# Four token tiles' products with the first factor on four column quarters of the array

### Which function is being tuned?

```python
attn = softmax(masked(q @ k.T / 8))        # 4 batches, 8 heads, 576 tokens, 64 wide; 4 heads local, 4 strided
x = (attn @ v) as (batch, 576, 512)
h = x.transpose(0, 2, 1) @ U @ V           # U is 576x32, the first factor; V is 32x576
u = x + h.transpose(0, 2, 1)
x = u + relu(u @ w1) @ w2                  # 512 -> 2048 -> 512
# then: Fourier mixing along tokens and channels, layer norm, and a second such MLP
```

### What was edited?

`project` lays U once, not three times, and puts the product of the j-th tile of a half into rows 32j to 32j+31 of a new bank, so that four tiles stand on four column quarters of the array; a fifth and sixth add to the first two quarters. DVE copies the whole bank to SBUF (`take_parts`), and one more product with a matrix of stacked identities (`gather`) adds the four parts and lays the sum three times. The spread's output gets a bank of its own. To make room for it, the scores have one pair of banks in place of two. The split, the spread and the adding come one step later, and the strided half's `project` is cut in two steps.

```diff
-        ux = [att2.take("u_loc_sb", [P, NL, 3 * RANK], f32), att2.take("u_str_sb", [P, NS, 3 * RANK], f32)]
+        ux = [att2.take("u_loc_sb", [P, NL, RANK], f32), att2.take("u_str_sb", [P, NS, RANK], f32)]
...
-        pair_bank = [ctx.enter_context(nc.psum_tensor(f"pair_bank{i}", [P, 2, 512], f32)) for i in range(2)]
...
-        xt_bank, o_bank, mix_bank, pt_bank = bank[4:]
+        pair_bank = ctx.enter_context(nc.psum_tensor("pair_bank", [P, 2, 512], f32))
...
+        g_bank, xt_bank, o_bank, h_bank, pt_bank = bank[3:]
...
+            def take_parts(mb, h):
+
+                dve.wait_ge(s_g, 2 * mb + h + 1)
+                if mb or h:
+                    dve.wait_ge(s_whole, 2 * mb + h)
+                nc.vector.tensor_copy(parts[:], g_bank[:, 0:2 * P]).then_inc(s_parts, 1)
+
             def mix_split(mb, h):
 
-                dve.wait_ge(s_g, 2 * mb + h + 1)
-                nc.vector.tensor_copy(mix[:], mix_bank[0:3 * RANK, 0:2 * P]).then_inc(s_gh, 1)
+                dve.wait_ge(s_whole, 2 * mb + h + 1)
+                if mb or h:
+                    dve.wait_ge(s_h, CH * mb + CT * h)
+                nc.vector.tensor_copy(mix[:], g_bank[0:3 * RANK, 0:2 * P]).then_inc(s_gh, 1)
...
                 if prev and n in (0, 5):
-                    mix_split(b - 1, n // 5)
+                    take_parts(b - 1, n // 5)
+                if prev and n in (1, 6):
+                    mix_split(b - 1, n // 6)
                 if cur:
                     mask_scores(n, b)
...
             weight_low(1)
+            mix_split(BATCH - 1, 1)
             weight_low(2)
...
             def scores(n, b):
                 g, r, k, h = NQ * b + n, rows_of(n), keys_of(n), int(n >= NL)
-                dst = pair_bank[g % 2]
-                if g >= 2:
-                    pe.wait_ge(s_masked, g - 1)
+                dst = pair_bank
+                if g:
+                    pe.wait_ge(s_masked, g)
...
                 for m in tiles:
-                    r = rows_of(m)
+                    r, j = rows_of(m), (m - first) % 4
                     pe.wait_ge(s_xn, NQ * mb + m + 1)
-                    ins = mm(mix_bank[0:3 * RANK, 0:2 * P], ux[h][0:r, m - NL * h, :],
+                    ins = mm(g_bank[RANK * j:RANK * j + RANK, 0:2 * P], ux[h][0:r, m - NL * h, :],
                              xn[h][0:r, m - NL * h, :, :].rearrange("p h d -> p (h d)"),
-                             start=(m == first), stop=(m == last))
+                             start=(m - first < 4), stop=(m == last or m - first >= 1 and m + 4 > last))
...
+            def gather(mb, h):
+
+                pe.wait_ge(s_parts, 2 * mb + h + 1)
+                mm(g_bank[0:3 * RANK, 0:2 * P], stack, parts[:], start=True, stop=True).then_inc(s_whole, 1)
...
                 if prev and n in (0, 5):
-                    spread(b - 1, n - n // 5)
+                    gather(b - 1, n // 5)
+                if prev and n in (1, 6):
+                    spread(b - 1, n - 1 - n // 6)
+                if prev and n == 3:
+                    project(b - 1, 1, range(NL, NL + 4))
                 if prev and n == 4:
-                    project(b - 1, 1, range(NL, NQ))
+                    project(b - 1, 1, range(NL + 4, NQ))
...
             hidden(0)
+            gather(BATCH - 1, 1)
             for s in range(STEPS):
```

More of the change, by code:

```diff
@@ L143, in program @@
         wraw = core.take("wraw", [P, RING, 512], f32)
-        ident = core.take("ident", [P, P], f32)
+        consts = core.take("consts", [P, P + 3 * RANK], f32)
+        ident, stack = consts[:, 0:P], consts[:, P:P + 3 * RANK]
         side_at = core.at
@@ L169, in program @@
         xt = [att2.take("xt_loc", [P, 2, SEQ], f32), att2.take("xt_str", [P, 2, SEQ], f32)]
+        parts = att2.take("parts", [P, 2 * P], f32)
         mix = att2.take("mix", [3 * RANK, 2 * P], f32r)
@@ L195, in program @@
         lnw = dft.take("lnw", [TT, 4, 2 * GROUPS], f32)
-        pair_bank = [ctx.enter_context(nc.psum_tensor(f"pair_bank{i}", [P, 2, 512], f32)) for i in range(2)]
-        bank = [pair_bank[i // 2][:, i % 2, :] for i in range(4)]
-        bank += [ctx.enter_context(nc.psum_tensor(f"bank{i}", [P, 512], f32)) for i in range(4, 8)]
-        xt_bank, o_bank, mix_bank, pt_bank = bank[4:]
+        pair_bank = ctx.enter_context(nc.psum_tensor("pair_bank", [P, 2, 512], f32))
+        bank = [pair_bank[:, i, :] for i in range(2)]
+        bank += [ctx.enter_context(nc.psum_tensor(f"bank{i}", [P, 512], f32)) for i in range(2, 8)]
+        g_bank, xt_bank, o_bank, h_bank, pt_bank = bank[3:]
         hid_bank, out_bank, side_bank = (bank[0], bank[1]), (bank[2], bank[3], bank[7]), (bank[4], bank[5], bank[6])
@@ L214, in program @@
         s_xt, s_xt_sb = sem("s_xt"), sem("s_xt_sb")
-        s_g, s_gh, s_mix, s_h, s_u = sem("s_g"), sem("s_gh"), sem("s_mix"), sem("s_h"), sem("s_u")
+        s_g, s_parts, s_whole, s_gh = sem("s_g"), sem("s_parts"), sem("s_whole"), sem("s_gh")
+        s_mix, s_h, s_u = sem("s_mix"), sem("s_h"), sem("s_u")
         s_wload = [sem(f"s_wload{i}") for i in range(RING)]
@@ L636, in _ @@
             nc.scalar.dma_start(masks_sb[:], masks).then_inc(s_const, 16)
-            nc.scalar.dma_start(ident[:], eye).then_inc(s_const, 16)
+            nc.scalar.dma_start(consts[:], eye).then_inc(s_const, 16)
             for b in range(BATCH):
@@ L730, in mask_scores @@
                     ins = nc.vector.tensor_tensor_reduce(
-                        out=probs[0:r, g % 4, k * i:k * i + k], in0=pair_bank[g % 2][0:r, i // 2, c:c + k],
+                        out=probs[0:r, g % 4, k * i:k * i + k], in0=pair_bank[0:r, i // 2, c:c + k],
                         in1=masks_sb[0:r, kind, 0:k], scale=-SCALE, scalar=3.0e38, op0=ALU.add, op1=ALU.min,
@@ L734, in mask_scores @@
                 ins.then_inc(s_masked, 1)
+            def take_parts(mb, h):
[3 more added lines that the diff above has]
+                nc.vector.tensor_copy(parts[:], g_bank[:, 0:2 * P]).then_inc(s_parts, 1)
             def mix_split(mb, h):
-                dve.wait_ge(s_g, 2 * mb + h + 1)
-                nc.vector.tensor_copy(mix[:], mix_bank[0:3 * RANK, 0:2 * P]).then_inc(s_gh, 1)
+                dve.wait_ge(s_whole, 2 * mb + h + 1)
+                if mb or h:
+                    dve.wait_ge(s_h, CH * mb + CT * h)
+                nc.vector.tensor_copy(mix[:], g_bank[0:3 * RANK, 0:2 * P]).then_inc(s_gh, 1)
                 dve.wait_ge(s_gh, 2 * mb + h + 1)
                 lo = slice(2 * RANK, 3 * RANK)
-                nc.vector.tensor_tensor(mix[lo, :], mix_bank[lo, 0:2 * P], mix[lo, :].bitcast(f32),
+                nc.vector.tensor_tensor(mix[lo, :], g_bank[lo, 0:2 * P], mix[lo, :].bitcast(f32),
                                         ALU.subtract).then_inc(s_mix, 1)
@@ L751, in add_u @@
                 if i % 2 == 0:
-                    nc.vector.tensor_tensor(acts[:, c, mb, 0:HALF], mix_bank[:, 0:HALF], x[:, 0:HALF],
+                    nc.vector.tensor_tensor(acts[:, c, mb, 0:HALF], h_bank[:, 0:HALF], x[:, 0:HALF],
                                             ALU.add).then_inc(s_u, 1)
                 else:
-                    nc.vector.tensor_tensor(acts[:, c, mb, HALF:HALF + 1], mix_bank[:, 0:1],
+                    nc.vector.tensor_tensor(acts[:, c, mb, HALF:HALF + 1], h_bank[:, 0:1],
                                             x[:, HALF:HALF + 1], ALU.add)
-                    nc.vector.tensor_tensor(acts[:, c, mb, HALF + 1:SEQ], mix_bank[:, 1:HALF],
+                    nc.vector.tensor_tensor(acts[:, c, mb, HALF + 1:SEQ], h_bank[:, 1:HALF],
                                             x[:, SEQ - 1:HALF:-1], ALU.add).then_inc(s_u, 1)
@@ L767, in dve_step @@
                 if prev and n in (0, 5):
-                    mix_split(b - 1, n // 5)
+                    take_parts(b - 1, n // 5)
+                if prev and n in (1, 6):
+                    mix_split(b - 1, n // 6)
                 if cur:
                     mask_scores(n, b)
-                if prev and n < 4:
-                    add_u(b - 1, n)
-                if prev and 5 <= n < 9:
+                if prev and 1 <= n < 5:
                     add_u(b - 1, n - 1)
+                if prev and 6 <= n < 10:
+                    add_u(b - 1, n - 2)
             for b in range(BATCH):
@@ L976, in _ @@
                 else:
-                    mix_split(BATCH - 1, 1)
+                    take_parts(BATCH - 1, 1)
                 if n == 2:
@@ L1076, in project @@
                     if mb or h:
-                        pe.wait_ge(s_u, CH * mb + (CT if h else 0))
-                    if mb == 0 and h == 0:
+                        pe.wait_ge(s_mix, 2 * mb + h)
+                    else:
                         pe.wait_ge(s_const2, 80)
                 for m in tiles:
-                    r = rows_of(m)
+                    r, j = rows_of(m), (m - first) % 4
                     pe.wait_ge(s_xn, NQ * mb + m + 1)
```

(23 more changed lines are left out.)

### What did one profiled run look like?

The page is one execution under the profiler, slowest core; times in us unless marked ns, Lnnn a source line. Parts: engine busy times, 40 slices in busy tenths (PEclk is TensorE's granted clock), DMA queues, the critical chain, the costliest instruction groups (busy, mean ns, idle before and its releaser), DMA issues. The chain is left out here.

```text
span 1001.3 us, 14639 instructions
## 1 busy us (share of the span) xinstructions
PE 986.4 (99%) x5648; PEld 885.7 (88%) x5648; DVE 424.3 (42%) x1204; ACT 303.3 (30%) x724; POOL 69.1 (7%) x96
## 2 busy tenths in 40 slices
PE   8999899999999999999999899999999999999998
PEld 6888789999999999999999799999999999999997
DVE  5877753122214423455738736544123522221221
ACT  7777632211223312121424412313112411111110
POOL 0000000000000000203303303220000000000000
PEclk9999999999999999999999999999999999999999
DMA  9950032022125512412606613332232422202200
GB/s 265 284 149 2 12 116 80 1 79 79 55 67 179 162 37 87 142 50 92 208 26 205 226 37 113 114 127 74 86 137 95 146 76 95 95 15 80 95 32 32
DMA packets 67222, 101.41 MB, mean 101 GB/s; under 512 B 27185, under 2 KB 34737, under 8 KB 67154
## 3 DMA queue, kind: packets, MB, share of 16 engines
q1 hardware_dynamic: 63666, 90.77, 28.2%
q0 software_dynamic: 3200, 9.45, 3.2%
q10 hardware_dynamic: 288, 0.26, 0.1%
HBM read 67.43 MB, written 33.03 MB: 100 GB/s over the span
## 5 line engine op out<-in xcount | busy, mean ns | idle before, releaser
L793 DVE SCALAR_TENSOR_TENSOR hl<-pair_bank,hh 128x384 fp32r<-128x384 f32 x192 | 106.9, 557 | 518.5 <-ACT hh L539 518.4
L539 ACT ACTIVATE hh<-pair_bank 128x384 fp32r<-128x384 f32 x192 | 94.3, 491 | 629.8 <-PE pair_bank L1151 629.8
L1149 PE MATMUL pair_bank<-uh,w1h 128*128 128x384 f32 x768 | 259.5, 338 | 1.4 <-DVE ul L788 1.4
L1151 PE MATMUL pair_bank<-uh,w1l 128*128 128x384 f32 x768 | 259.0, 337 | 0.0
L1150 PE MATMUL pair_bank<-ul,w1h 128*128 128x384 f32 x768 | 257.9, 336 | 0.0
L1167 PE MATMUL pair_bank<-w2h,hl 128*128 128x512 f32 x384 | 152.1, 396 | 0.0
L1149 PEld LDWEIGHTS pair_bank<-uh,w1h 128*128 128x128 f32 x768 | 144.3, 188 | 8.7 <-DVE ul L788 1.7
L1165 PE MATMUL pair_bank<-w2h,hh 128*128 128x512 f32 x384 | 151.5, 395 | 0.0
L1166 PE MATMUL pair_bank<-w2l,hh 128*128 128x512 f32 x384 | 151.4, 394 | 0.0
L1150 PEld LDWEIGHTS pair_bank<-ul,w1h 128*128 128x128 f32 x768 | 144.3, 188 | 6.8
L1151 PEld LDWEIGHTS pair_bank<-uh,w1l 128*128 128x128 f32 x768 | 144.1, 188 | 0.0
(11 more groups left out here) (110 smaller groups left out, 971.3 us busy)
## 6 DMA issues: line engine op xcount, KB each, us to landing
wraw<-w SPq DMA_DIRECT2D x64, 256.0 KB, 3.0
half<-res SPq DMA_DIRECT2D x36, 256.0 KB, 2.1
res<-half SPq DMA_DIRECT2D x12, 768.0 KB, 5.8
u_in<-un_t SPq DMA_DIRECT2D x12, 768.0 KB, 4.7
u_t<-acts SPq DMA_DIRECT2D x4, 1152.0 KB, 5.1
u_in<-u_t SPq DMA_DIRECT2D x6, 768.0 KB, 5.5
mixed<-res SPq DMA_DIRECT2D x18, 256.0 KB, 2.5
x<-mixed POOLq DMA_DIRECT2D x24, 192.0 KB, 5.2
```

The costliest lines, as they stand in the source:

```text
L539: nc.scalar.activation(hh[:, s % 2, :], hid_bank[s % 2][:, 0:GT], ACT.Relu).then_inc(s_hh, 1)
L793: nc.vector.scalar_tensor_tensor(hl[:, s % 2, :], hid_bank[s % 2][:, 0:GT], 0.0, hh[:, s % 2, :].bitcast(f32), ALU.max, ALU.subtract).then ...
L1149: mm(dst, w1h[:, f, c, :], uh[i][:, c, :], start=(c == 0), stop=False)
L1151: ins = mm(dst, w1l[:, f, c, :], uh[i][:, c, :], start=False, stop=(c == CT - 1))
```

### What were the times without the change?

| | us |
|---|---|
| median of three runs (lowest to highest) | 1022.3 (1006.57 to 1030.56) |
| the profiled execution, own time | 1003.1 |
| its span in the trace | 1001.3 |
| PE busy (matmuls) in the span | 986.4 |
| PE busy with weight loads | 885.7 |
| DVE busy | 424.3 |
| ACT busy | 303.3 |

### What was expected?

TensorE was taken to bound attention, the only stage touched. Seven halves gaining 6 us and the last half about 2, less 2 for copies and longer chain, gave about -6 us: 1016 us, between 1000 and 1030.

### What happened to the run time?

The kernel now needs 1.0% more time.

The kernel with the change takes 1018.5 us (median of ten runs, 1007.12 to 1030.84), the kernel before 1006.62 us (median of ten, 1003.88 to 1030.56). The ratio is 1.0104 with a 95% interval of 1.0074 to 1.0135: about 1% slower, a small loss that stands clear of the noise, where a small gain was forecast. The ratio leaves out runs more than 1.5% longer than the fastest of their kernel, four of the ten before (1022.3 to 1030.56 us) and one of the ten after (1030.84 us). The 1022.3 us given for the kernel before was a median of three runs, two of which were among its longer ones. The profiled execution after took 1020.79 us, and its span is 17.7 us longer than before.

A forecast was written before the change was run, and what follows sets the result against it.

The forecast's parts named there:

- the single pair of score banks should not bind: Attention's scores: masking ended at 79.56 us, next scores began at 80.10, so 0.54 us of slack, partly used in some steps.
- the sum: Whole kernel: gains of 6 us and about 2 us, less 2 us for copies and longer chain, about -6 us.
- at full clock: Attention stage: TensorE was taken to run at full clock, with a matmul under way in 29.75 of 30 us.
- TensorE is the bound in attention, so time taken off it shortens the stage: Attention: TensorE busy 29.75 of 30 us, so less TensorE time shortens it unless DVE (23.81) or ACT (22.41) takes over.
- Four tiles on quarters overlap in about 0.8 us: Products with U in attention: a group of four tiles takes some 0.8 us instead of about 2.
- The gather costs about 0.5 us per half: Added product after each half's products with U: costs about 0.5 us, as one tile did.
- A half gains about 0.9 us after the gather: Products with U: a half falls from about 2.8 to 1.4 us; less the gather, seven halves gain 6 us.
- The open end of attention gains about 2 us: Last half's products, 3.70 us at attention's end: moving four of five tiles one step earlier gains about 2 us.
- The strongest way to the other side: Attention: DVE, masking between two sets of scores, falls behind; TensorE waits some 0.5 us in each of 44 steps, 1038 us.

### Why was the prediction wrong?

The forecast was a gain of about 6 us; measured was a loss of about 1%. **The main cause is TensorE's clock.** With one pair of score banks, TensorE idles for 1.15, 1.03 and 0.55 us in the first four tiles of attention, where the pipeline is still filling; the granted clock then falls to 0.50 and stays there past 58 us, and the twelve tiles from the fifth on take 47.97 us in place of 29.88. Three runs show it. With a second pair of banks for the first eight tiles alone, the changed kernel kept its clock at 1.00 and took 998.92 us (1005.3 before, ratio 0.9911). With the waits kept but filled with products of zeros it took 1001.1 us (ratio 0.9939). With those waits put into the kernel before, and nothing else, it took 1019.47 us (ratio 1.0126).

The step that failed is the sentence that the single pair of score banks should not bind, by the 0.54 us between the end of a masking and the next scores; so the sum had no term for waits in the fill, nor for a lower clock, and those twelve tiles took 18.1 us longer. That slack was read at 78 us, in the filled pipeline, and there it is right: with one pair from the ninth tile on the kernel before took 1006.05 us (1005.91 before, ratio 0.9998). It was taken to hold for all 44 tiles, also for the first four, in which TensorE has hardly any other work between two sets of scores. The gap itself could have been read ahead: scores for 0.71 us, from their end at 78.58 to the end of the masking at 79.56 another 0.98 us, then the next scores: with nothing in between, the same rows give a gap of about a microsecond. What it does to the clock could not be read there, since the kernel before kept 1.00 behind a gap of 1.77 us in the same tiles. But "at full clock" was read from one stretch, 30 to 60 us, and carried into a kernel that idles in other places.

That the measured 1018.5 us lies close to the forecast 1016 us is luck. The forecast was counted from 1022.3 us, the median of three runs, and ten runs put the kernel before at 1006.62; this error of 15.7 us is about as large as the loss that was not foreseen.

The other steps, one by one:

- *TensorE is the bound in attention, so time taken off it shortens the stage:* right. With the clock held by the second early pair, tiles 11 to 22 (one batch) take 27.15 us where the kernel before takes 28.88.
- *Four tiles on quarters overlap in about 0.8 us:* right, and a little better: 0.64 us.
- *The gather costs about 0.5 us per half:* right: 0.60 us from start to end, and the next scores start 0.52 us after it.
- *A half gains about 0.9 us after the gather:* two halves a batch gained 28.88 - 27.15 = 1.73 us, so 0.87 us each, copies and longer chain included.
- *The open end of attention gains about 2 us:* not in the kernel after. The stretch from the last scores to the first MLP product is 3.1 us shorter, but the next one, up to the first product with w2, at the lower clock for most of its first product group, is 2.7 us longer: 0.4 us in all. Here too the clock was left out: the 3.70 us of the last half's products before the change were taken at a granted clock of 0.50 to 0.56 (124 to 128 us), and the same five products took 2.35 us at 1.00 (from 40.11 us). With the waits of the first tiles filled, the clock also stayed at 1.00 through this end, and the two stretches were 3.2 us shorter than before; why it did not fall there is open.
- *The strongest way to the other side, DVE falling behind and TensorE waiting in each of the 44 steps, 1038 us:* not what happened. Between 10 and 120 us the kernel after waited for a masking once, for 0.55 us, still in the fill. The loss arises behind the waits of three tiles and not from a wait in every step.

The sum was thus near for the work itself: at equal clock the changed kernel is some 5 to 8 us faster. Single runs show it, each with its mean granted clock over the span:

| kernel | clock: us | clock: us | clock: us |
|---|---|---|---|
| before | 0.997: 1003.85 | 0.994: 1005.22 | 0.986: 1013.02 |
| after | 0.984: 1007.12 | 0.977: 1014.94 | 0.972: 1020.49 |
| after, second early pair | 0.999: 994.37 | 0.995: 999.14 | |
| after, waits filled | 0.998: 996.92 | 0.993: 1001.5 | |
| before, early waits added | 0.986: 1014.0 | 0.980: 1019.23 | |

A hundredth of the mean clock is worth about 10 us: after the change, 0.984 to 0.972 goes with 13.4 us. Those kernels with the narrow products lie near one line, those without near another 5 to 8 us above it (at 0.994, 1005.22 beside 999.14 at 0.995 and 1001.5 at 0.993; at 0.986, 1013.02 beside 1007.12 at 0.984). What moved the change from gain to loss is where it stands on its line.

Not explained in full: the last 3.2 us of the difference, behind the first products with w2. Part of it lies near 590 us, where TensorE waits for DVE in both kernels, but in the kernel after the clock dipped to 0.58 for 4 us behind it, in the kernel before it stayed at 1.00. The other traces bear on this: with such a dip (two early pairs, waits filled, early waits added to the kernel before) this part took 870.0 to 871.1 us, as against 871.6 after the change; without one (one pair from the ninth tile on) it took 868.6, as against 868.4 before. The dip thus comes without the narrow products too; what decides whether it comes is open.

### What carries over to other kernels?

Before a buffer is taken out of a pipeline, look at its fill and drain as well as at its steady state: the slack there is another, and TensorE's idle time there can cost a clock that stays low long after the wait is over. When a kernel with less work gets slower, compare the granted clock and the count of records per stretch before looking for a new wait; a TensorE that is 100% busy may be running at half pace. Where short waits in the fill can't be avoided, a few products of zeros into a free bank can hold the clock (here 11 of them, worth 17 us at the median).

### What did the runs show of the hardware?

- Not every idle stretch brought the clock down. In its profiled run the kernel before waited 1.77 and 0.72 us for data in its first tiles and stayed at 1.00; the kernel after waited 1.15, 1.03 and 0.55 us for the masking and fell to 0.50. The runs do not settle which of the gaps decides.
- The kernel before is not safe from a low clock either. Its run of 1030.49 us had a mean granted clock of 0.967, and three of thirteen runs in another series took 1022.38 to 1028.12 us at 0.971 to 0.976. There is no trace of these runs, so where their clock was low is not shown.
- Once low, the clock stayed at 0.50 for 46 us with PE busy all the time in the records, and came back at a different time in each kernel: near 59 us after the change, near 42 us in the kernel before with early waits added. The ten runs of the changed kernel, from 1007.12 to 1030.84 us, have mean clocks from 0.984 to 0.960, the longer the run the lower in the main; that the clock came back at a different time in each of them is likely but not shown, as there is a trace of only one.
- The Trainium skill, "TensorE: Matmul & The Clock Gate", section "Part 1: The HAM clock gate (the "warmup" mystery)", states that the default is the throttled clock, and that activity of the array releases it. This case agrees on the fall (1.00 to 0.50 behind gaps of about a microsecond), and the clock held at 1.00 by products of zeros fits it. The return fits it less well: steady records of small products, 276 in 46 us, left the clock at 0.50, and for such products the measurement counts.
